# Local attention in 58-query blocks taken two at a time, and sums of four values by a matrix on TensorE

## The diff under test

A local unit is now two blocks, each of 58 queries with their 64 keys, computed as 64 x 64 scores of which 58 rows are used. So the four heads and two blocks fill a PSUM bank of 512 columns, a group has five local units and four of the means, and the whole has 36 units and not 52. The transposes take two blocks at once (128 columns of weights), and the value products contract over 64 rows, one block at a time, with the transposes between. The second load of the values and VectorE's adds are gone; TensorE multiplies the values' windows by a matrix of ones and zeros, and VectorE copies the result from PSUM. All but two local units now subtract the maxima on VectorE, and all units of the means have their sums from ScalarE's exponentials.

```diff
-QB = 64
-NL = S // QB
-KW = QB + 2 * HALO
-KC = 128
+KW = 64
+QB = KW - 2 * HALO
+NBLK = -(-S // QB)
+NB = 2
+NL = NBLK // NB
+NC = NB * NH
+FSTEP = NB * QB // FACTOR
+FPAD = 2 * FSTEP
-LAG_T, LAG_V, LAG_O = 4, 5, 6
+LAG_T, LAG_V, LAG_O = 3, 4, 5
...
-BIASED = ((4, 6, 8), (1, 3, 5, 6, 7), (1, 3, 6), tuple(range(NL)))
+POOL_V_AT = ((4, 6), (14, 16), (20, 22), (23, 25))
+KEEP_V_AT = ((5, 7), (15, 17), (21, 23), (24, 26))
+BIASED = ((3,), (), (), (3,))
...
         def summed(g):
-            return group_of(g) == SUMMED_GROUP
+            return not local(g)
...
         def score_bank(g):
-            return SA[g % 4] if g < FOUR_BANKS else SA[(g + 2) % 3]
+            return SA[g % 3]
...
-            def sum_values(b, n):
...
-                first = vd[:, :, :, :] if n else vquad[:, :, :, 0, :]
-                nc.vector.tensor_tensor(vd[:, :, :, :], first, vquad[:, :, :, n + 1, :],
-                                        ALU.add).then_inc(vd_done, 1)
+            def keep_fours(b, kt):
+
+                dve.wait_ge(vf_done, 2 * b + kt + 1)
+                if b >= 2:
+                    dve.wait_ge(pv_done, NU * (b - 1))
+                nc.vector.tensor_copy(vd[b % 2][:, kt], VF[0:HK, :].rearrange("p (x c) -> p x c", x=2)).then_inc(vd_done, 1)
...
                     for rows in halves:
-                        mm(bank[rows, :].rearrange("p (a b) -> p a b", a=NH)[:, :, 0:KW], identb[rows, rows],
-                           mask[rows, which, None, :].broadcast_to((64, NH, KW)), start=True, stop=False,
-                           skip_group_check=True)
+                        mm(bank[rows, :].rearrange("p (a j b) -> p a j b", a=NH, j=NB), identb[rows, rows],
+                           mask[rows, None, which:which + NB, :].broadcast_to((64, NH, NB, KW)), start=True,
+                           stop=False, skip_group_check=True)
                     for a in range(NH):
-                        for rows in halves:
-                            last = mm(bank[rows, KC * a:KC * a + KW], q[rows, a, QB * i:QB * i + QB],
-                                      k[rows, a, QB * i:QB * i + KW], start=False, stop=True, skip_group_check=True)
+                        for j in range(NB):
+                            t, c = QB * (NB * i + j), column(a, j)
+                            for rows in halves:
+                                last = mm(bank[rows, c:c + KW], q[rows, a, t:t + KW], k[rows, a, t:t + KW],
+                                          start=False, stop=True, skip_group_check=True)
...
-                        for a in range(NH):
-                            last = nc.tensor.transpose(bank[0:KW, 128 * a:128 * a + 128],
-                                                       prob[:, n % SRING, a, 0:KW], ident[:, :])
+                        for a in range(NC // 2):
+                            last = nc.tensor.transpose(bank[:, 128 * a:128 * a + 128],
+                                                       prob[:, n % SRING, a, 1:2 * KW + 1], ident[:, :])
...
+            def fours_of_values(b, kt):
...
+                ready(pe, vd_done, 2 * b + kt)
+                for u in range(2 * kt, 2 * kt + 3):
+                    c = FPAD + HK * kt - FSTEP * u
+                    last = mm(VF[0:HK, :], fours[:, c:c + HK], vwin[b % 2][:, u].rearrange("p x c -> p (x c)"),
+                              start=(u == 2 * kt), stop=(u == 2 * kt + 2))
+                last.then_inc(vf_done, 1)
...
+            def local_values(g, j):
...
+                else:
+
+                    pe.wait_ge(pj_done, n + 1)
+                for a in range(NH):
                     for x in range(2):
-                        for a in range(NH):
-                            c = QB * (2 * x + a // 2)
-                            last = mm(output_bank(g)[halves[a % 2], c:c + QB],
-                                      vwin[b % 2][:, x, i, D * a:D * a + D],
-                                      probT[:, n % 2, a, QB * x:QB * x + QB],
-                                      start=True, stop=True, skip_group_check=True)
...
+                        t = column(a, 0) + KW * x
+                        c = QB * (NB * (2 * x + a // 2) + j)
+                        last = mm(output_bank(g)[halves[a % 2], c:c + QB],
+                                  vwin[b % 2][halves[j], i, x, D * a:D * a + D],
+                                  probT[halves[j], n % 2, t:t + QB],
+                                  start=True, stop=True, skip_group_check=True)
+                last.then_inc((pj_done, pv_done)[j], 1)
...
                 qk(g)
+                old = g - LAG_V
+                if old >= 0 and local(old):
+                    local_values(old, 0)
                 if g >= LAG_T:
                     transposes(g - LAG_T)
-                if g >= LAG_V:
-                    values(g - LAG_V)
+                if old >= 0 and local(old):
+                    local_values(old, 1)
+                if old >= 0 and not local(old):
+                    down_values(old)
+                for v in range(NG):
+                    if g in POOL_V_AT[v]:
+                        fours_of_values(v, POOL_V_AT[v].index(g))
```

More of the change, by code:

```diff
@@ L39 @@
 G_ALL = NU * NG
-K_PARTS = (0, 132, 324, 576)
-Q_PARTS = (0, 128, 320, 576)
-V_PARTS = (1, 4, NL)
-LAG_T, LAG_V, LAG_O = 4, 5, 6
-SRING = 5
-DRING = 5
-FOUR_BANKS = 33
+K_PARTS = (0, 128, 352, 576)
+Q_PARTS = (0, 128, 356, 576)
+V_PARTS = (1, 3, NL)
+LAG_T, LAG_V, LAG_O = 3, 4, 5
+SRING = 4
+DRING = 4
 HC = 384
@@ L80 @@
 NPIECE1, NPIECE2 = 3 * J1, 2 * J2
[L83 to L97, removed]
-POOL_X_LOW = (5, 6)
-SUM_FOUR_AT = ((4, 6, 8, 9), (1, 3, 6, 9), (1, 3, 6, 9), (1, 3, 4, 9))
-SUM_V_AT = ((11, 12, 12), (5, 7, 10), (10, 11, 12), (5, 6, 7))
-ADD_DOWN_AT = (3, 4, 5, 6)
-BIASED = ((4, 6, 8), (1, 3, 5, 6, 7), (1, 3, 6), tuple(range(NL)))
-SUMMED_GROUP = NG - 1
+COMBINE_AT = ((13, 13, 14, 14), (22, 22, 23, 24))
+HIGH_AT = ((14, 14, 15, 15, 16, 16, 16), (23, 23, 24, 24, 25, 25, 25))
+POOL_LOW_AT = ((15, 15, 16, 16, 17), (25, 26, 26, 27, 28))
+DVE_LOW_AT = ((16, 17), (27, 28))
+SQUARES_AT = (17, 19, 22, 24)
+SUM_SQ_AT = (20, 23, 25)
+SUMS_AT = (26, 26, 26, 27, 27, 27)
+ROOT_AT = (28, 28, 28, 28, 28, 28, 29, 29, 29, 29, 29, 29)
+DIAG_AT = 29
+SPREAD_AT = (30, 32)
+NORM_AT = (31, 31, 31, 31, 32, 32, 32, 32)
+COMBINE_X_AT = (33, 33, 33, 34)
+X_HIGH_AT = (33, 33, 34, 34, 34, 35, 35)
+X_LOW_AT = (34, 34, 34, 35)
+POOL_X_LOW = (5, 6)
+SUM_FOUR_AT = ((2, 3, 4, 5), (1, 2, 4, 5), (1, 2, 4, 5), (1, 2, 4, 5))
+POOL_V_AT = ((4, 6), (14, 16), (20, 22), (23, 25))
+KEEP_V_AT = ((5, 7), (15, 17), (21, 23), (24, 26))
+ADD_DOWN_AT = (2, 3, 4, 5)
+BIASED = ((3,), (), (), (3,))
 def fused_kernel(nc, q_d, k_d, v_d, w1_d, w2_d, rms_d, out_d):
@@ L140, in fused_kernel @@
         rs = sb("rs", [128, 3, 2 * TT], stack=early)
-        mask = sb("mask", [128, 3, KW], bf16, stack=early)
+        mask = sb("mask", [128, 4, KW], bf16, stack=early)
         identb = sb("identb", [128, 128], bf16, stack=early)
@@ L154, in fused_kernel @@
         qs, kp, vwin = [None, None], [None, None], [None, None]
[L155 to L160, removed]
+        qs[0] = sb("qs0", [128, NH, SW], stack=att)
+        kp[0] = sb("kp0", [128, NH, SW], stack=att)
+        vwin[0] = sb("vwin0", [128, NL, 2, GC], stack=att)
+        sb("pad0", [128, 3504], stack=att)
+        vd = [sb("vd0", [HK, 2, 2, GC], stack=att), None]
+        fours = sb("fours", [128, 2 * FPAD + HK - FSTEP // 2], stack=att)
+        sb("pad1", [128, 2780], stack=att)
+        qs[1] = sb("qs1", [128, NH, SW], stack=att)
+        kp[1] = sb("kp1", [128, NH, SW], stack=att)
         qd = sb("qd", [128, NH, SDP], stack=att)
         kd = sb("kd", [128, NH, SD], stack=att)
[L163 to L166, removed]
+        vwin[1] = sb("vwin1", [128, NL, 2, GC], stack=att)
+        vd[1] = sb("vd1", [HK, 2, 2, GC], stack=att)
+        prob = sb("prob", [128, SRING, NC // 2, 2 * KW + 2], stack=att)
+        probT = sb("probT", [128, 2, NC * KW], stack=att)
         pd = sb("pd", [128, DRING, NQ, SD + 2], stack=att)
         pdT = sb("pdT", [HK, 2, 2, NQ, 2, QD], stack=att)
-        mxl = sb("mxl", [128, SRING, NH], stack=att)
-        sml = sb("sml", [128, SRING, NH], stack=att)
-        nml = sb("nml", [128, SRING, NH], stack=att)
+        mxl = sb("mxl", [128, SRING, NC], stack=att)
+        sml = sb("sml", [128, SRING, NC], stack=att)
+        nml = sb("nml", [128, SRING, NC], stack=att)
         mxd = sb("mxd", [128, DRING, NQ], stack=att)
@@ L367, in weights_of, with for_each, scores_as_weights @@
             n = nth(g)
-            return prob[:, n % SRING, :, 0:KW] if local(g) else pd[:, n % DRING, :, 0:SD]
+            if local(g):
+                return prob[:, n % SRING, :, 1:2 * KW + 1].rearrange("p a (s k) -> p a s k", s=2)
+            return pd[:, n % DRING, :, 0:SD]
         def summed_of(g):
             n = nth(g)
-            return prob[:, n % SRING, :, 0:KW + 1] if local(g) else pd[:, n % DRING, :, 0:SD + 1]
```

(137 more changed lines are left out.)

59 lines of the change are left out of this document (26 added, 33 removed).

## The program it belongs to

```
# q, k, v: batch 4, heads 8, sequence 576, head_dim 64, float32; factor 4, Sd 144
q_d, k_d, v_d = means of each four neighbouring rows of q, k, v
out_d = softmax(q_d k_d^T / 8) v_d              # 144 rows, each repeated four times
mask = abs(pos_i - pos_j) < 4                   # local attention: 3 keys to each side
out_local = softmax(where(mask, q k^T / 8, -1e9)) v
x = (repeat(out_d, 4) + out_local)              # 2304 tokens x 512
x = x / rms(x) * rms_g
x = (silu(x w_gate) * (x w_val)) w_out          # 512 -> 1536 -> 512
x = square(relu(x w_in)) w_out2                 # 512 -> 2048 -> 512
```

## Where the time went without the edit

| | |
|---|---|
| median of 3 runs | 945.58 us (942.38 to 953.68) |
| profiled execution: span | 941.2 us |
| first matmul of the feed-forward products starts at | 123.8 us |
| 40 to 50 us: busy PE, DVE, ACT, POOL of 10 us; granted clock | 10.00, 9.45, 8.04, 8.91; 1.00 |
| 50 to 60 us | 8.93, 9.73, 8.89, 9.90; 1.00 |
| 70 to 80 us | 10.00, 9.70, 8.26, 9.64; 1.00 |
| 80 to 90 us | 10.00, 9.83, 8.53, 8.86; 0.85 |
| 110 to 120 us | 9.25, 9.89, 9.65, 5.66; 0.72 |
| VectorE's twelve adds of the values, L1004 | 11.2 and 5.4 us |
| longest waits of TensorE's matmuls and weight loads before 124 us | 5.9 us for the loads of the queries, 5.2 us for a constant made by GpSimd, both at the start; no other semaphore wait totals over 2.4 us |
| VectorE's longest wait there, for the scores | 4.5 us in 4 times |

### One profiled run, no edit

The page is one execution under the profiler, slowest core; times in us unless marked ns, Lnnn a source line. Parts: engine busy times, 40 slices in busy tenths (PEclk is TensorE's granted clock), DMA queues, the critical chain, the costliest instruction groups (busy, mean ns, idle before and its releaser), DMA issues.

```text
span 941.2 us, 17735 instructions
## 1 busy us (share of the span) xinstructions
PE 918.3 (98%) x6056; PEld 830.9 (88%) x6056; DVE 643.3 (68%) x962; ACT 447.6 (48%) x1155; POOL 590.7 (63%) x627
## 2 busy tenths in 40 slices
PE   7999999999989999999999999999999999999998
PEld 6778778999989999989999988898989898989896
DVE  7899956788885678875555796667864466744443
ACT  5798966444465444465444465242533233423231
POOL 3589678788887678877677764555564445444420
PEclk9999979999999999999999999999999999999999
DMA  9884012222111111111111221212030101030101
GB/s 280 218 247 110 22 57 79 69 68 68 45 46 46 45 47 46 45 46 46 46 45 45 91 68 46 90 45 68 23 111 25 45 23 46 24 112 23 46 1 67
DMA packets 57673, 63.94 MB, mean 68 GB/s; under 512 B 5616, under 2 KB 50544, under 8 KB 57200
## 3 DMA queue, kind: packets, MB, share of 16 engines
q1 hardware_dynamic: 56000, 61.63, 21.9%
q10 hardware_dynamic: 1584, 1.18, 0.4%
HBM read 58.07 MB, written 4.72 MB: 67 GB/s over the span
## 4 chain that ended last, share of the span: by engine, by line
PE 78%; DVE 3%; issue 1%; ACT 1%; POOL 0%; DMA 0%; ACTq 0%; DVEq 0%
PE bank L1464 43%; PE bank L1519 21%; PE bank L1494 14%; DVE xs L1102 1%; DVE prod L1176 0%; ACT xs L755 0%; DVE vt L1170 0%; ACT wst L719 0%; PE bank L1474 0%; DVE wo L1215 0%; POOL wst L597 0%; DVE wst L1109 0%; DMA out_dram<-xT 0%; DVE gt L1170 0%; ACT xT L838 0%
## 5 line engine op out<-in xcount | busy, mean ns | idle before, releaser
L1464 PE MATMUL bank<-xs,wst 128*128 128x384 f32 x2520 | 503.2, 339 | 5.2 <-DVE vt L1170 2.0
L1464 PEld LDWEIGHTS bank<-xs,wst 128*128 128x128 f32 x2520 | 441.0, 188 | 29.3 <-issue 8.0
L597 POOL TENSOR_TENSOR wst<-wraw,wst 128x256 fp32r<-128x256 f32 x240 | 231.0, 981 | 132.6 <-ACT wst L719 131.1
L1519 PE MATMUL bank<-wo,gs 128*128 128x512 f32 x864 | 218.4, 393 | 1.4 <-ACT xT L838 0.8
L1494 PE MATMUL bank<-hb,wo 128*128 128x512 f32 x864 | 189.0, 336 | 1.3 <-DVE hb L1188 1.3
L1519 PEld LDWEIGHTS bank<-wo,gs 128*128 128x128 f32 x864 | 160.4, 188 | 29.8 <-DVE gs L1209 1.1
L1494 PEld LDWEIGHTS bank<-hb,wo 128*128 128x128 f32 x864 | 146.0, 188 | 9.9 <-issue 1.6
L1170 DVE TENSOR_TENSOR vt<-u,bank 128x384 f32<-128x384 f32 x120 | 66.2, 552 | 125.5 <-PE bank L1464 125.5
L719 ACT CAST wst<-wraw 128x256 fp32r<-128x256 f32 x360 | 123.4, 406 | 3.3 <-DMA wraw<-w_dram 1.4
L580 POOL TENSOR_TENSOR wraw<-wraw,stage 128x256 f32<-128x256 f32 x60 | 51.4, 856 | 100.4 <-DMA wraw<-w_dram 100.1
L799 ACT ACTIVATE sig<-gt 128x384 f32<-128x384 f32 x72 | 37.8, 526 | 123.0 <-DVE gt L1170 121.9
(11 more groups left out here) (110 smaller groups left out, 1034.1 us busy)
## 6 DMA issues: line engine op xcount, KB each, us to landing
wraw<-w_dram SPq DMA_DIRECT2D x180, 128.0 KB, 2.3
stage<-w_dram SPq DMA_DIRECT2D x60, 128.0 KB, 2.1
woraw<-w_dram SPq DMA_DIRECT2D x28, 256.0 KB, 3.0
vquad<-v_dram SPq DMA_DIRECT2D x16, 288.0 KB
out_dram<-xT SPq DMA_DIRECT2D x18, 256.0 KB, 2.9
vwin<-v_dram SPq DMA_DIRECT2D x28, 140.0 KB
kp<-k_dram SPq DMA_DIRECT2D x3, 1152.0 KB, 7.8
qs<-q_dram SPq DMA_DIRECT2D x3, 1152.0 KB, 12.3
```

The costliest lines, as they stand in the source:

```text
L597: nc.gpsimd.tensor_tensor(b[:, 1, :], w_source(w, p), b[:, 0, :].bitcast(fp32), ALU.subtract).then_inc(wlp_done, 1)
L1464: last = mm(XY[s % 2][:, 0:HC], wst[:, u % 2, p, pw, 128 * k:128 * k + 128], xs[:, p, px, k, :], start=(p not in CONTINUES and i == 0 and ...
L1519: last = mm(ACC[t][:, :], gs[:, v % 2, m, px, 128 * t:128 * t + 128], wo[:, 2 * j + m, pw, :], start=(j == 0 and n < 18 and i == 0), stop= ...
```

## Forecast, written ahead of the run

The prediction took TensorE as the one bound of the attention: some 15 to 20 us more work there, less 6 to 9 us hidden, ending 8 to 10 us later, at 954 us, with a range of 938 to 967 us.

## Timing with the edit

Slower: a run takes 1.6% more time than it did.

The changed kernel took 961.49 us (960.73 to 963.61, four runs). The kernel before, now with a fourth run, has a median of 947.68 us (942.38 to 953.68). The ratio is 1.0158, with a 95% interval of 1.0108 to 1.0208: 14 us by the medians, 15 by the ratio. The profiled execution of the changed kernel has a span of 959.7 us. That of the kernel before (941.2 us) lies near its fastest run, so the two traces differ by more than the medians do, 18.5 us.

What follows compares the result with a forecast made beforehand.

Steps and rivals of the forecast that it cites:

- the sums of the values at 21 to 26 us of TensorE: In the attention: 24 new matmuls, 48 records of 512 columns at 0.43 to 0.55 us each, add 21 to 26 us.
- the local units at 63 us: In the attention on TensorE: twenty local units of 3.15 us take 63 us, where 36 took 68.
- its step that TensorE becomes the one bound: In the attention: TensorE gains some 15 to 20 us of work and becomes the one bound, while VectorE and ScalarE lose work.
- the term of 6 to 9 us that it took back: In the attention: 6 to 9 us hidden, by shorter TensorE waits and shorter slow-clock stretches such as 110 to 120 us.
- VectorE at 12 to 16 us less: In the attention: VectorE loses 16.6 us of adds, gains copies and wider subtractions, sheds sums to ScalarE: 12 to 16 less.
- The other side: In the attention: VectorE paces, matrix sums fill TensorE's gaps; 13 us sooner, 932 us; chance 0.04 for faster by over 2%.

## Review

### Why the prediction was right in its range, and what its reason left out

It said 954 us, 938 to 967, with TensorE the cause; the kernel took 961.5 us, so direction and range held. It came out 14 to 15 us slower, and not 8 to 10.

**Main cause.** The changed kernel is slower because TensorE, which sets its pace, has more to do and waits longer at the end. The traces of the two kernels differ by 17.9 us at the first matmul of the feed-forward part. The sums of the values put 21.8 us on TensorE (eight groups of 2.72 us), and the local units take 8 us less (twenty of 3.02 us, 60 us, where 36 of 1.90 were 68): 13.8 us more work. In the last nine units the timeline shows 10.8 us of waits of TensorE (5.43, 0.85, 3.58 and 0.90), and in the last thirteen of the kernel before 2.0 (0.75 and 1.29). Some 4 us came back earlier: the fourth group begins 11.5 us later, with 15.8 us more work ahead of it. That the sums stand on the path is shown by making them twice: 982.3 us, 20.9 of 21.8 us more.

**But without the sums the new tiling is no faster.** With no sums of values on any engine the new tiling took 957.4 us, only 4 us less, and the old tiling 937.9 us: 19.5 us apart, although TensorE has less to do in the new one. With the sums on VectorE the old tiling took 947.7 us and the new one 967.5. So in the new tiling the sums are no dearer on TensorE (961.5) than on VectorE (967.5), and the tiling itself costs 18 to 20 us wherever both tilings were run. The fourth corner, the old tiling with the sums on TensorE, was not run. There TensorE, without the sums, is busy 10.00 of 10 us in every ten from 20 to 100 us. If all of 21.8 us came on top of 937.9, the time would be 959.7 us (an estimate), about that of the changed kernel; so it is not shown that the tiling, and not the place of the sums, is the worse half of the change.

**How the tiling loses.** Without the sums, a local unit takes 3.02 us on TensorE. On VectorE it takes 2.28 us, or 3.55 us where a sum of four keys or queries stands in it. Before, TensorE took 1.90 us; VectorE took 1.41 us in a unit that subtracts and 0.92 in one that does not, and 1.24 more for a sum. The trace of the kernel before, one unit of each kind and a sum:

```profile
14.97 0.44 DVE L947 TENSOR_REDUCE mxl<-bank 128x4 f32<-128x280 f32 x1
...
16.38 0.43 DVE L947 TENSOR_REDUCE mxl<-bank 128x4 f32<-128x280 f32 x1
...
17.30 1.32 DVE L994 TENSOR_REDUCE qd<-qs 128x288 f32<-128x1152 f32 x1
18.54 0.44 DVE L947 TENSOR_REDUCE mxl<-bank 128x4 f32<-128x280 f32 x1
```

By these times (an estimate for the second group of heads) VectorE needs 15.2 us for five local units with three sums among them, as long as TensorE with 15.1; before, it needed some 14 us for nine units where TensorE took 17.1. So it has nothing in hand and falls behind. TensorE waits 1.33 and 1.09 us at the step to the means in the first two groups, and 1.38 and 0.69 us in the third for ScalarE's copies. Behind these waits it runs at half clock: 38.8 us at a mean of about 0.52, in the run without sums.

Two runs test this chain. With VectorE's sums of keys and queries left out as well, the time fell from 957.4 to 937.5 us. With 8.2 us of useless matmuls put ahead of the three waits, it fell to 952.7 us, and the granted clock at 20 to 40 us was 1.00 and not 0.59 and 0.73. In the first two groups, where the filler held the clock at 1.00, the third group began at 55.9 us with 5.4 us of filler ahead of it, against 60.7 without filler and 55.5 in the old tiling. So there the waits and the half clock were the whole loss. The last group is apart from this: it makes 9.8 of the 20.0 us between the two traces without sums.

The Trainium skill, page "TensorE: Matmul & The Clock Gate", section "Part 1: The HAM clock gate (the "warmup" mystery)", says that TensorE's clock is held at 1.2 GHz by default and that activity releases it to 2.4. The rows agree in the two levels: the same scores take 1.09 us where the granted clock is 1.00 and 1.82 us where it is about half (0.52).

**The terms of the sum.** The prediction put the sums of the values at 21 to 26 us of TensorE: 21.8 measured. It put the local units at 63 us: 60 measured. Both were right, and so was its step that TensorE becomes the one bound, as far as the changed kernel goes.

**The steps that failed.** First, the term of 6 to 9 us that it took back, from shorter waits of TensorE and a better clock towards the end. Some 4 us came back in the first three groups, and more than that was lost behind them: the last nine units took 43.1 us where thirteen took 36.7, with the wait of 5.43 us for VectorE's chain of the norm and half clock behind it. Moving that wait behind the next unit cut it to 1.90 us and gave 2.9 us in the trace, 0.8 us in the medians. Secondly, the prediction put VectorE at 12 to 16 us less and then left it out, as an engine off the path. Its busy time fell by 6.8 us over the span, and in a local stretch it was 9.79 of 10 us busy, while it was 5.55 in the units of the means. A total says nothing of that. In the changed kernel the sums on TensorE mostly cover this; the runs without them show it.

**The other side.** The way to a faster kernel that it named, VectorE as the pacer and 13 us to gain, was half right: taking the adds out of the old tiling gave 8 to 9 us. The changed kernel took the adds off VectorE too, and the new tiling filled VectorE's local stretches again.

**Why a cheaper sum hid this.** With the sums in one pass, 0.80 us a group and not 2.72, the kernel still took 957.5 us. In the changed kernel the float32 sums stand at the waits and work as filler: take them out, and the waits and the half clock come in their place. The Trainium skill, page "FP8 and Floating Point Precision", section "TensorE Precision Notes", counts four passes for a true float32 matmul; the ratio of 3.4 between these two groups is near that.

**What stays open.** How the 19.5 us divide between the larger units, the subtractions that moved to VectorE (18 of 20 local units now, 16 of 36 before), and the new places of the sums of keys and queries was not tried. The old tiling without key sums was not run, so the 20 us that their removal gave in the new one are not all shown to be lateness. Nor was the changed kernel run without them, so what a lighter VectorE would be worth to it is not known. The filler covered three waits only, and the waits of the last nine units were not taken out.

### What to carry to other kernels

Balance engines per stage and per unit, not in sum: here coarser units, with less work in total for TensorE, left VectorE nothing in hand, and it came late at the end of a stretch. To double a cost shows whether it is on the path, to take it out shows what lies under it; here the first cost 21 us and the second gave 4, so do both before you call it the cause. And split a change with two parts into all its corners: old and new tiling, each with and without the sums, told what neither part's own cost could. The corner that was left out here, the old tiling with the new sums, is the one that would say which half of the change was the worse.

### What the chip showed that was not expected

In the new tiling without sums, a wait of 1.33 us on TensorE, ahead of float32 matmuls of 58 to 144 columns without further gaps, was followed by 14 us at a clock of 0.52, and waits of 1.38 and 0.69 us at 76 to 81 us by 16 us at 0.50. In the changed kernel a wait of 1.71 us ahead of matmuls of 512 columns was followed by no fall. So added matmuls could make the program faster: with 8.2 us more of TensorE work the first matmul of the feed-forward part came 5.6 us sooner, and the kernel took 952.7 us and not 957.4.
